# Attention and two expert layers: keys for the states a unit sooner, two values added on GpSimd from unit 1 on, a new order at the front

### Which function is being tuned?

```python
for t in range(S):                       # S = 768, B = 2, 8 heads of D = 48
    cur = einsum('bhd,bhe->bhde', u * k[t], v[t])
    y[t] = einsum('bhd,bhde->bhe', r[t], state + cur)
    state = w * state + einsum('bhd,bhe->bhde', k[t], v[t])
x = y as (1536, 384)                     # then 4 gated experts, F = 1024
out = sum_e p[:, e] * (relu(x @ w1[e]) @ w2[e])
x = out                                  # then one layer of 2048 with elu
y = elu(x @ w_in) @ w_out
```

### What does the change do?

`ADDED_BY_PE` goes from 6 to 1: only unit 0 now has its two scaled values added by TensorE (two matmuls with the identity for each chunk); units 1 to 5 get an addition on POOL and one transpose for each chunk, as units from 6 on had. `keys_for_states(v + 1)` comes after `values(v)` and before the splits of unit `v`, where `keys_for_states(v)` came after `products(v)`. Three of the splits (`f` 2, 4 and 6) move a unit later. On VectorE `dots(1)` comes ahead of the states of unit 0, and in unit 4 the last three levels of unit 5 come after the mask. The rows for `un` are made in one go ahead of the four transposes, two loads of `r` and `k` become one, and ScalarE writes one block of zeros early.

```diff
@@ -56,9 +58,9 @@
...
 FRONT = 4
-ADDED_BY_PE = 6
+ADDED_BY_PE = 1
 WHI_AT = [2, 3, 3, 4, 4, 5, 5, 6]
-WLO_UNIT = [3, 4, 4, 5, 5, 6, 6, 7]
+WLO_UNIT = [3, 4, 5, 5, 6, 6, 7, 7]
 assert D <= HP and KT * (HP - D) == D and THIRDS * TW == S and LW <= 512 and TW + 2 * D <= 512 and LW + 2 * D <= 512
@@ -157,7 +159,6 @@
...
         rT = [a[:, 0:TW] for a in rkT]
-        kT = [a[:, TW:2 * TW] for a in rkT]
         nat = [region(5 * CW) for _ in range(2)] + [acc[:, 5 * CW * i:5 * CW * (i + 1)] for i in range(EARLY - 2)]
@@ -336,8 +337,7 @@
...
                     sp.wait_ge(r0_done, old + 1)
-                sp.dma_start(kT[b], k_t[v]).then_inc(rk_in[b], 16)
-                sp.dma_start(rT[b], r_t[v]).then_inc(rk_in[b], 16)
+                sp.dma_start(rkT[b], rk_t[v]).then_inc(rk_in[b], 16)
 
@@ -471,7 +471,7 @@
...
                 b, g = v % 2, v % GP
-                wait(pool, rk_in[home(v)], 32 * loads(v))
+                wait(pool, rk_in[home(v)], 16 * loads(v))
                 if v >= 2:
@@ -504,11 +504,15 @@
...
             keys_for_states(0)
+            wait(pool, nat_in[home(1)], 48 * loads(1))
+            keys_for_states(1)
             for v in range(1, NU):
                 products(v)
-                keys_for_states(v)
                 queries_for_states(v)
                 values(v)
+                if v + 1 < NU:
+                    wait(pool, nat_in[home(v + 1)], 48 * loads(v + 1))
+                    keys_for_states(v + 1)
                 for f in range(U8):
@@ -530,7 +534,7 @@
...
                 if l == 0:
-                    dve.wait_ge(rk_in[home(v)], 32 * loads(v))
+                    dve.wait_ge(rk_in[home(v)], 16 * loads(v))
                 ins = nc.vector.tensor_tensor(qk[:, b, :, l, :].rearrange("p k (m h) -> p k m h", h=n // 2),
@@ -554,6 +558,7 @@
...
                     dve.wait_ge(lmask_got, 16)
+                    dve.wait_ge(zeroed, 1)
                 nc.vector.tensor_tensor(am[:, :, :], psAB[:, :, 0:LW], lmask[:, :].unsqueeze(1).broadcast_to(
@@ -645,6 +650,7 @@
...
                     level(1, 4)
+                    dots(1)
                 state(u, 0)
@@ -652,7 +658,8 @@
...
                 state(u, 2)
-                dots(u + 1)
+                if u:
+                    dots(u + 1)
                 state(u, 3)
@@ -665,9 +672,8 @@
...
                     gate_shares()
-                level(u + 2, 2)
-            level(LAG + 1, 3)
-            level(LAG + 1, 4)
+                if u < LAG - 1:
+                    level(u + 2, 2)
             for u in range(LAG, KS):
@@ -675,6 +681,14 @@
...
                     states(u)
+                if u == LAG:
+                    low_step(j)
+                    dots(u + 1)
+                    for l in range(2, NL):
+                        level(u + 1, l)
+                    levels(u + 2)
+                    low_step(j + 1)
+                    continue
                 t, r = divmod(u - LAG - 1, GP)
@@ -814,6 +828,13 @@
...
 
+            def zero_rows(b, p):
+                to = nat[b][p:p + HS, K_BEFORE:, :].rearrange("p a s -> p (a s)")
+                return to.rearrange("p (i n) -> p i n", n=P)
+
+            act.wait_ge(warm, 1)
+            nc.scalar.copy(zero_rows(FRONT, 0), am[0:HS, 0, 0:P].unsqueeze(
+                1).broadcast_to([HS, 2 * CW // P, P])).then_inc(zeroed, 1)
             for to, rows in nat_parts(0):
@@ -821,7 +842,7 @@
...
             act.wait_ge(un_mm, 1)
-            nc.scalar.copy(un[:, 0, :], psH2[1][:, 0:D2]).then_inc(un_done, 1)
+            nc.scalar.copy(un[:, 0, :], psW2[1][:, 0:D2]).then_inc(un_done, 1)
             act.wait_ge(table, TABLES)
@@ -831,12 +852,9 @@
...
             nc.scalar.copy(un[:, 1:, :].rearrange("p i d -> p (i d)"), psH2[1][:, D2:GP * D2]).then_inc(un_done, 1)
-            for b in range(FRONT, EARLY):
-                for p in range(0, P, SC):
-                    zeros = nat[b][p:p + HS, K_BEFORE:, :].rearrange("p a s -> p (a s)")
-                    nc.scalar.mul(zeros.rearrange("p (i n) -> p i n", n=P),
-                                  ident[p:p + HS, :].unsqueeze(1).broadcast_to([HS, 2 * CW // P, P]), 0.0).then_inc(
-                                      zeroed, 1)
+            for b, p in list(itertools.product(range(FRONT, EARLY), range(0, P, SC)))[1:]:
+                nc.scalar.mul(zero_rows(b, p), ident[p:p + HS, :].unsqueeze(1).broadcast_to([HS, 2 * CW // P, P]),
+                              0.0).then_inc(zeroed, 1)
             for u in range(KS):
@@ -1035,14 +1053,14 @@
...
             pe.wait_ge(ones_done, 1)
-            pe.matmul(psH2[1][:, 0:D2], ones, un_row[:, 0:D2], start=True, stop=True).then_inc(un_mm, 1)
+            pe.matmul(psW2[1][:, 0:D2], ones, un_row[:, 0:D2], start=True, stop=True).then_inc(un_mm, 1)
+            pe.matmul(psH2[1][:, D2:GP * D2], ones, un_row[:, D2:], start=True, stop=True,
+                      skip_group_check=True).then_inc(un_mm, 1)
             pe.wait_ge(ident_got, 16)
...
             mm.then_inc(tr_mm, 1)
-            pe.matmul(psH2[1][:, D2:GP * D2], ones, un_row[:, D2:], start=True, stop=True,
-                      skip_group_check=True).then_inc(un_mm, 1)
             scores(0)
@@ -1065,6 +1083,7 @@
...
                         pe.wait_ge(pn_done, 1)
+                        pe.wait_ge(un_done, 1)
                         update(0)
@@ -1157,7 +1176,7 @@
...
     arrays = {
-        "r_t": channels(r), "k_t": channels(k),
+        "rk_t": np.concatenate([channels(r), channels(k)], axis=2),
         "rows": np.concatenate([tokens(r), tokens(k), tokens(v)], axis=2),
```

More of the change, by code:

```diff
@@ L1 @@
 from contextlib import ExitStack
+import itertools
 import concourse.bass as bass
@@ L100, in before, with build @@
     return None if v < EARLY else v - 2 if v >= EARLY + 2 else v - EARLY
-def build(nc, r_t, k_t, nat_rows, v_l, w_t, u_row, dp, w_units, ident_in, lmask_in, out):
+def build(nc, rk_t, nat_rows, v_l, w_t, u_row, dp, w_units, ident_in, lmask_in, out):
     p_scratch = nc.dram_tensor("p_scratch", [E * (TOK // P), P], F32, kind="Internal").ap()
@@ L1118, in _ @@
                     tile(G, i, G == E)
-_ARGS = ["r_t", "k_t", "rows", "v_l", "w_t", "u_row", "dp", "w_units", "ident", "lmask"]
+_ARGS = ["rk_t", "rows", "v_l", "w_t", "u_row", "dp", "w_units", "ident", "lmask"]
 def kernel(r, k, v, w, u, moe_domain_probs, moe_w1, moe_w2, moe2_w_in, moe2_w_out):
```

### What did one profiled run look like?

One profiled execution on the slowest core, in us unless ns is written; L12 is line 12 of the kernel. 1 busy time (PEld: TensorE's weight loads), 2 busy tenths in 40 slices (PEclk: granted clock), 3 DMA queues, 4 the chain that ended last, 5 costly groups with the idle time before them and its releaser, 6 DMA issues.

```text
span 684.6 us, 14484 instructions
## 1 busy us (share of the span) xinstructions
PE 667.7 (98%) x5749; PEld 570.5 (83%) x5749; DVE 324.7 (47%) x652; ACT 175.9 (26%) x310; POOL 196.3 (29%) x246
## 2 busy tenths in 40 slices
PE   7689999999999999999999999999999999999997
PEld 5588999999988888888888888888888887888886
DVE  6868687775221323333231513232655455645454
ACT  3231111111331112411112311214432234323231
POOL 7997675763340002600003500005400004300000
PEclk9999999999999999999999999999999999999999
DMA  8775555451540000310001400002300002001001
GB/s 248 194 257 177 179 148 150 120 147 36 191 133 1 0 0 23 125 36 0 0 0 46 138 0 0 0 0 73 111 1 0 0 0 92 1 0 46 30 16 46
DMA packets 26255, 47.33 MB, mean 69 GB/s; under 512 B 4145, under 2 KB 15586, under 8 KB 26082
## 3 DMA queue, kind: packets, MB, share of 16 engines
q1 hardware_dynamic: 25970, 46.30, 22.1%
q10 hardware_dynamic: 240, 0.39, 0.2%
HBM read 43.12 MB, written 2.38 MB: 66 GB/s over the span
## 4 chain that ended last, share of the span: by engine, by line
PE 88%; POOL 4%; issue 2%; DVE 2%; DMA 2%; ACT 1%; SPq 0%; POOLq 0%; DVEq 0%
PE psW L898 10%; PE psW L899 10%; PE psW L900 10%; PE psYH L899 8%; PE psYH L900 8%; PE psYH L898 8%; PE psAB L899 6%; PE psAB L900 6%; PE psAB L898 6%; PE psH L899 4%; PE psH L900 4%; PE psH L898 4%; POOL w_lo L443 2%; PE psAB L934 2%; PE psYH L968 1%
## 5 line engine op out<-in xcount | busy, mean ns | idle before, releaser
L443 POOL TENSOR_TENSOR w_lo<-raw,w_hi 128x768 fp32r<-128x768 f32 x48 | 90.3, 1896 | 349.3 <-ACT w_hi L783 349.3
L898 PE MATMUL psW<-h_hi,w_hi 128*128 128x512 f32 (+1 forms) x384 | 136.6, 356 | 0.5 <-DVE h_lo L751 0.4
L900 PE MATMUL psW<-h_hi,w_lo 128*128 128x512 f32 (+1 forms) x384 | 134.1, 349 | 0.0
L899 PE MATMUL psW<-h_lo,w_hi 128*128 128x512 f32 (+1 forms) x384 | 134.1, 349 | 0.0
L898 PEld LDWEIGHTS psW<-h_hi,w_hi 128*128 128x128 f32 x384 | 72.5, 189 | 12.6 <-issue 0.9
L900 PEld LDWEIGHTS psW<-h_hi,w_lo 128*128 128x128 f32 x384 | 72.6, 189 | 9.3
L899 PEld LDWEIGHTS psW<-h_lo,w_hi 128*128 128x128 f32 x384 | 72.6, 189 | 9.2
L708 DVE SCALAR_TENSOR_TENSOR h_lo<-psAB,h_hi 128x512 fp32r<-128x512 f32 x36 | 24.9, 692 | 101.3 <-ACT h_hi L805 101.3
L900 PE MATMUL psAB<-x,w_lo 128*128 x180 | 70.0, 389 | 0.0
L898 PE MATMUL psAB<-x,w_hi 128*128 x180 | 70.0, 389 | 0.0
L899 PE MATMUL psAB<-x,w_hi 128*128 x180 | 70.0, 389 | 0.0
(11 more groups left out here) (127 smaller groups left out, 1089.2 us busy)
## 6 DMA issues: line engine op xcount, KB each, us to landing
raw<-in_w_units SPq DMA_DIRECT2D x48, 384.0 KB, 3.0
arena<-in_rows SPq DMA_DIRECT2D x19, 288.0 KB, 2.9
arena<-in_v_l SPq DMA_DIRECT2D x20, 240.0 KB, 3.6
arena<-p_scratch SPq DMA_DIRECT2D x1, 2304.0 KB, 10.1
out<-acc SPq DMA_DIRECT2D x9, 256.0 KB, 2.1
arena<-in_k_t SPq DMA_DIRECT2D x20, 112.0 KB, 2.3
arena<-in_r_t SPq DMA_DIRECT2D x20, 112.0 KB, 3.1
arena<-in_rows SPq DMA_DIRECT2D x38, 48.0 KB, 3.0
```

The source lines that it names most:

```text
L443: nc.gpsimd.tensor_tensor(w_lo[:, f, :], raw[:, f % RAW, :], w_hi[:, f, :].bitcast(F32), ALU.subtract).then_inc(w_done, 1)
L898: pe.matmul(o, a_hi, b_hi, start=start, stop=False, skip_group_check=True)
L899: pe.matmul(o, a_hi, b_lo, start=False, stop=False, skip_group_check=True)
L900: return pe.matmul(o, a_lo, b_hi, start=False, stop=stop, skip_group_check=True)
```

### How long did it take before?

| | us |
|---|---|
| median of 3 runs | 686.4 (685.76 to 690.04) |
| profiled execution, its own time | 686.53 |
| its span | 684.6 |
| PE busy | 667.7 (98%) |
| DVE busy | 324.7 (47%) |
| POOL busy | 196.3 (29%) |
| ACT busy | 175.9 (26%) |

### What happened to the run time?

New time over old: 1.0096, so slower.

| | before | after |
|---|---|---|
| median, us | 686.43 (685.76 to 690.04, 4 runs) | 693.45 (692.68 to 693.9, 4 runs) |
| ratio | | 1.0096, 95% interval 1.0062 to 1.0131 |
| profiled execution, its own time | 686.53 | 692.68 |
| its span | 684.6 | 690.7 |

The kernel became slower by about 1%, or 7 us. Every ratio in this document is of fast runs, and one run of 1696.34 us, of the kernel with the additions back on TensorE, is left out of its ratio as a slow one. These are the head of the page of the kernel after, its slices of TensorE and of the granted clock, and one of the costliest groups.

The account below looks back on a forecast made before the run. TensorE's order and POOL's queue up to the last split bound the first 70 us. TensorE's gains were to be eaten by POOL's queue, summing to about zero: 686.2 us, range 684.0 to 687.8.

Parts of the forecast that it names:

- TensorE is the limit behind 70 us, so the front's loss goes to the end one for one: Behind 70 us TensorE is busy almost without a break, so time won or lost earlier reaches the end one for one.
- Five additions at 0.75 us and one key product at 0.55 us, 4.3 us in all, come into GpSimd's full queue: Work added to POOL's already full queue ahead of the last split: 3.75 us of additions plus 0.55 us, 4.3 us.
- Of the idle 2.47 and 1.12 us, 2.2 us will be taken back: POOL's idle times while waiting for the dots; earlier dots and fuller work should take 2.2 us of them.
- Split 7 holds step 7: POOL's last of eight splits ends near 57.8 us, about 2.1 later; TensorE's step needing it begins 0.8 to 1.1 later.
- The forecast's own slower case: POOL's idle at the front stays, as TensorE and VectorE pace the dots; last split 2 us later still, kernel 688.5 us.
- TensorE gains 1.25 us ahead of the first scores: At TensorE's start, 1.25 us goes away because the rows for un no longer stand behind the transposes.
- Waits for splits take the place of waits for keys, and 0.92 us for keys in unit 8 comes back: On TensorE, 3.3 us of key waits give way to split waits; the 0.92 us key wait at 66.21 us is regained.

### Why was the prediction wrong, point by point?

The forecast was 686.2 us, no change, with a range up to 687.8 us. The time was 693.45 us.

**The main cause.** The queue of GpSimd reached the last weight splits of the first expert (the making of `w_lo`, the low half of a weight) about 6 us later, and TensorE waited for them three times, 3.9 us in all. In the traces the last split ended at 61.55 us instead of 55.74 us. The unit behind it, unit 7, began on TensorE at 63.16 us instead of 58.06 us, which is 5.1 of the 6.1 us that the span grew. The traces of the other kernels bear this out for two of the three parts of the change, and not for the third:

| added to the kernel before | median, us (before on that chip) | span of the trace later by | unit 7 later by |
|---|---|---|---|
| all | 693.45 (686.43) | 6.1 | 5.1 |
| additions on GpSimd | 690.1 (687.2) | 5.8 | 2.8 |
| keys sooner, splits later | 690.5 (686.7) | 5.8 | 6.4 |
| new front | 690.3 (686.7) | 3.8 | 0.4 |
| keys, splits and front | 693.4 (687.2) | 6.9 | 7.6 |
| additions and front | 692.3 (687.2) | 4.2 | 2.9 |
| additions, keys and splits | 692.9 (686.7) | 2.7 | 2.3 |
| all, with matmuls of no use | 695.8 (687.2) | 11.2 | 8.9 |
| all, first unit's rows issued first | 689.7 (686.7) | 3.6 | 3.5 |
| new front, first unit's rows issued first | 688.95 (686.8) | 2.0 | 0.1 |

Each trace is one execution: that of additions, keys and splits is the shortest of ten, that of the additions the longest of nine. With the additions, or with the keys sooner, unit 7 came 2.3 to 8.9 us late. With the additions alone TensorE lost another 3.0 us behind unit 7, in stops of 0.56, 0.70 and 1.75 us for its own code (the last section). With the front alone it came 0.4 us late, and the loss was one stop of TensorE of 3.03 us at 91.46 us, of the same kind. By the medians the parts alone cost 2.9, 3.8 and 3.6 us, any two 5.1 to 6.2 us, and all three 7.0 us. By the ratios they add up for any two, and that the third adds so little is not clear of the noise. In the full kernel, with the first unit's rows issued ahead of ScalarE's zeros, where they stood before, the last split ended 1.6 us sooner than in the full change, unit 7 began 1.6 us sooner, and the median was 689.7 us.

**"TensorE is the limit behind 70 us, so the front's loss goes to the end one for one": right for the most part.** 5.1 us were lost by the start of unit 7. The forecast had 0.9 us coming back behind it, from a wait for keys at 66.21 us. That wait is gone, and still 1.0 us more is lost there: between that unit and the end the notable waits sum to 2.75 us (0.70, 0.30 and 1.75) where they were 1.69 us (0.92, 0.49 and 0.28). The 0.70 and 1.75 us are waits of TensorE for its own code.

**"Five additions at 0.75 us and one key product at 0.55 us, 4.3 us in all, come into GpSimd's full queue": right.** One addition took 1.67 - 0.93 = 0.74 us in the trace after.

**"Of the idle 2.47 and 1.12 us, 2.2 us will be taken back": this is the step that failed.** The two waits went, but as much came back at other places. GpSimd waited 0.32, 1.68, 0.19, 1.30 and 0.20 us on its way to the last splits, 3.69 us, against 3.59 us before in those two. Its whole idle time between its first product and the last split, short gaps included, went from 4.36 to 5.22 us, of which five gaps of 0.15 us belong to the additions. Nothing was taken back. Added work fills an idle time only if what that idle time waits for comes no later. The 1.68 us ended with unit 2's work on TensorE and VectorE, which ran late itself (VectorE's dots for unit 3, which those values need, ended at 24.4 us). The 1.30 us was for rows from memory. With the keys a unit sooner GpSimd asks for the rows of unit 6 before the splits of unit 5, but the queue that issues their load waits until a split has freed a buffer of weights. Timeline of the issues after:

```profile
30.57 4.94 SPq L327 DMA_DIRECT2D raw<-in_w_units  x2
35.60 1.31 SPq L348 DMA_DIRECT2D arena<-in_rows  x3
```

The issue of two loads of weights stood for 4.94 us, until the split at 33.30 us had ended at 35.1 us, and the rows of unit 6 went out behind it at 35.60 us. They landed at about 40.6 us, and GpSimd had asked for them from 39.3 us on. In the kernel before they went out at 34.04 us and were not asked for until 42.86 us. With the keys sooner and nothing else GpSimd stood 3.30 us for those rows and 2.11 us for the rows of unit 8, and TensorE waited 2.48 us for a split behind the first. There the rows of unit 6 had gone out at 32.91 us, sooner than before, and GpSimd asked for them at 35.86 us: the wait came from asking early and from the load's own time, not from a split that held the load back. That the two work on each other in a loop, from the splits to the load of rows, to the keys, and to the next splits, is argued from these times; no run breaks the loop. The forecast took the load as early enough without placing it.

**Missing altogether: the first product on GpSimd began at 6.62 us instead of 5.33, 1.3 us late.** The zeros that ScalarE now writes first bring its table load with them, and both stood ahead of the issue of the first rows. The forecast named the early block of zeros, but gave it no price. With 4.3 us of work, 1.3 us of late start and 0.1 us more of idle time the sum is 5.7 us, and the last split moved by 5.8 us. The forecast had 2.1 us: the 2.2 us of idle time and these 1.3 us are nearly all of the 3.7 us by which it missed.

**"Split 7 holds step 7": a smaller miss.** Split 6 had moved a unit later too, into one pair with split 7, and TensorE was held by it: step 6 waited until 59.81 us, as split 6 ended, and step 7 came 2.27 us later, 0.53 us behind the end of split 7. With the forecast's own time for the last split (57.8 us) this order lets step 7 begin at about 58.4 us, where the forecast had 57.8 to 58.1 us.

**The forecast's own slower case** was that GpSimd's idle time stays, at 688.5 us. The idle time did stay. The case was short by the late start of 1.3 us, by this order of the splits and by what was lost behind unit 7.

**"TensorE gains 1.25 us ahead of the first scores": the gain was there, and of no use.** The scores began 2.5 us sooner, at 7.09 us, and TensorE then waited 2.16 us for the first values, which need the late rows. The first unit's values went in 0.78 us sooner than before (10.06 us against 10.84).

**"Waits for splits take the place of waits for keys, and 0.92 us for keys in unit 8 comes back": right in kind.** The waits for keys of 3.3 us went, and 3.9 us of waits for splits came. Of how late the seventh and eighth steps would be, the forecast said 0.8 to 1.1 us; it was 5.1 us.

**The granted clock.** The kernel after ran three stretches (8 to 16, 18 to 26 and 32 to 40 us) with the clock at 0.57 in the mean; in shorter windows within them it read 0.50, the level of 1.2 GHz. Ahead of each, TensorE had been idle: 2.16 us, 1.99 us (a stop for code), and 1.87 and 1.03 us. The lines of the first expert step show it, as they start 0.21 us apart for 256 columns, against 0.12 us at the full clock. The Trainium skill, "TensorE: Matmul & The Clock Gate", "Wait — 56ns, not 53.3ns?", has a start-to-start of the columns over 1.2 GHz for the cold array; for 256 columns that is an estimate of 213 ns, and by that the trace agrees. That the idle times made the clock fall looks likely, but no run shows it. Of the first stretch only the part behind 14 us is new, as the kernel before ran at half the clock up to there (the last section). With matmuls of no use in the gaps the clock read 1.00 through the first 20 us and the kernel took 695.8 us, but they put the first unit off by 3.8 us themselves. The kernel with the rows issued first had its clock at 0.57 in 18 to 28 us and in 32 to 40 us and was 3.7 us faster by the medians. Slow matmuls of the first two expert steps cost about 1.7 us (4.34 us for both after, 2.6 before), but the next step had to wait 1.16 us for its split all the same. What the clock adds through the start of units 1 to 3 stays open.

**What stays open.** No run shows whether the three parts really cost less together than alone, nor what the clock adds, nor why a packet of TensorE's code comes late with the new front. With only the front, rows issued first, the kernel took 688.95 us against 686.78, and its trace has a stop of 2.76 us of this kind, more than the 2.0 us by which its span grew.

### What carries over to other kernels?

- Idle time on an engine is free room only if its releaser doesn't move. Before work is put into a full in-order queue, follow what each later wait of it needs, above all loads that another queue issues in order behind a load that waits for this one.
- ScalarE's first copy had its table load of 1.28 us ahead of it in these traces, in whatever place it stood. Issue the loads of that queue ahead of it: they started at 0.75 us then, and at 1.59 us behind it.
- Where several parts of a change lengthen the same path, take out two at a time as well as one, and try each alone on the kernel before. Here each part alone cost 2.9 to 3.8 us of the 7.0 us, and undoing one gave back 0.8 to 2.0 us by the medians, less than the intervals can tell from nothing.
- Look at single traces beside the medians. Two parts of this change cost nearly the same, 3.8 and 3.6 us, one by late splits and one by a stop for code 30 us further on.

### What did the runs show of the hardware that was not expected?

TensorE can stop in the middle of a run of equal matmuls with no releaser in the profile. Lines of the timeline of PE in the kernel after:

```profile
140.74 0.67 PE L952 MATMUL psAB<-arena 48*64 48x64 f32 x31
143.17 0.35 PE L952 MATMUL psAB<-arena 48*64 48x64 f32 x9 [1.75 <-issue]
```

Of 40 matmuls of one loop 31 run, and the rest follow after a wait of 1.75 us. The transfers of the trace show what it waited for. Among the packets that started in 140 to 141 us in the kernel after, and in 88 to 89 us in the kernel with the front alone, there is one of code each. These are its lines (packets, MB, share of 16 engines):

```profile
q8 instruction: 1, 0.02, 7.3%
```

```profile
q8 instruction: 1, 0.02, 6.3%
```

The first is 16 KB, starts at 140.42 us and takes 1.17 us; it landed at 141.59 us, and TensorE went on 1.58 us later, at 143.17 us. The second landed at 89.81 us, and TensorE went on at 91.46 us, 1.65 us later, after its stop of 3.03 us. In the eleven traces of this case the timeline of TensorE has 36 waits of 0.25 us or more with no releaser. Each of them ended 1.25 to 1.65 us after such a packet had landed, and these packets are 6 to 7 us apart on average between 16 and 216 us. Behind that the traces have few of them and no such stop. So these stops are waits for code. The Trainium skill, "Runtime: NRT & Kernel Launch", "Instruction fetch mechanics", says that an engine's instructions are streamed in blocks through a DMA queue and that the cost of crossing a block is mostly hidden. By that the trace agrees on the blocks, while the cost was not hidden here, as 1.75 and 3.03 us show.

Where the stops fall moves with the program. Waits of 1.22 to 1.75 us stood near 140 us in five of the six kernels with the additions on GpSimd, whose TensorE stream is six matmuls shorter in each of five units; the sixth, with 42 matmuls of no use, had 1.48 us at 84.60 us. Without the additions it was 0.49 us at 130 us (the kernel before), 0.76 us at 132 and 136 us or 0.21 us at 137 us. With the keys sooner alone 1.91 us stood at 57.90 us. With the front alone the packet behind the 3.03 us came 8.1 us after the one ahead of it, where the kernel before has 3.5 to 6.2 us between them in that stretch. In the kernels before and after these stops sum to about the same, 4.4 us, but behind unit 7 to 0.5 us before and 2.5 us after. What makes a packet late is not shown.

The granted clock in the records of the kernel before read 1.00 all through, and yet pairs of its matmuls of 128 columns started 0.43 us apart at 11.42, 11.85 and 12.28 us, and 0.22 us apart at 16.31, 16.53 and 16.75 us. Two pairs of each:

```profile
11.42 0.63 PE L954 MATMUL psYH<-ident,vv 128*128 128x128 f32 x2
11.85 0.63 PE L953 MATMUL psYH<-ident,vv 128*128 128x128 f32 x2
...
16.31 0.39 PE L954 MATMUL psYH<-ident,vv 128*128 128x128 f32 x2
16.53 0.39 PE L953 MATMUL psYH<-ident,vv 128*128 128x128 f32 x2
```

So the kernel before, too, had a stretch at half the clock, which its records don't show. It ended by about 14.5 us: 38 matmuls of the next unit's scores took 0.75 us at 14.56 us, and 1.28 us at 14.36 us in the kernel after. The Trainium skill, "TensorE: Matmul & The Clock Gate", "Seeing it yourself", warns that the trace events of this clock have been seen to be unreliable; by that the trace agrees.
